# A linear-attention and channel-mixing kernel: the first stage rebuilt, with weights split earlier, the output gate by tanh, and running maxima spread in two parts

### What is the reference?

```python
def _attn_ref(q, k, v, i_gate, f_gate, o_gate) -> np.ndarray:      # batch, heads, seq, head_dim = 4, 8, 768, 40
    B, H, S, D = q.shape
    C = np.zeros((B, H, D, D), dtype=np.float32)
    n = np.zeros((B, H, D), dtype=np.float32)
    m = np.full((B, H), -1e+30, dtype=np.float32)
    y = np.zeros_like(q)
    for t in range(S):
        kt, vt, qt = (k[:, :, t], v[:, :, t], q[:, :, t])
        m_new = np.maximum(f_gate[:, :, t] + m, i_gate[:, :, t])
        f_stab = np.exp(f_gate[:, :, t] + m - m_new)
        i_stab = np.exp(i_gate[:, :, t] - m_new)
        m = m_new
        C = f_stab[:, :, None, None] * C + i_stab[:, :, None, None] * np.einsum('bhd,bhe->bhde', vt, kt)
        n = f_stab[:, :, None] * n + i_stab[:, :, None] * kt
        h_tilde = np.einsum('bhde,bhe->bhd', C, qt)
        nq = np.einsum('bhd,bhd->bh', n, qt)[:, :, None]
        denom = np.maximum(np.abs(nq), 1.0)
        o = 1.0 / (1.0 + np.exp(-o_gate[:, :, t]))
        y[:, :, t] = o * h_tilde / denom
    return y.astype(np.float32)
...
def _moe_ref(x, U, V, w_ch1, w_ch2) -> np.ndarray:
    xt = x.transpose(0, 2, 1)
    h = xt @ U @ V
    u = x + h.transpose(0, 2, 1)
    ch = np.maximum(u @ w_ch1, 0.0) @ w_ch2
    return (u + ch).astype(np.float32)
...
def reference(**kwargs):
    ...
    x = np.ascontiguousarray(attn_out.transpose(0, 2, 1, 3)).reshape(B, S, H * D)
    return _moe_ref(x=x, **moe_kwargs)   # U 768x32, V 32x768, w_ch1 320x1280, w_ch2 1280x320
```

### What was edited?

The raw w_ch1 lands in buffers that are idle in this stage (`g_max`, `out_sb`, `x_sb`) and is loaded early; w_ch2 is loaded in five pieces, and only the last two of eleven pieces are split inside the dense part. A split is now two steps, the high part on ScalarE and the low part on VectorE, which may stand apart in the order. The sigmoid is made as half of (1 + tanh(x/2)): ScalarE makes the tanh, VectorE adds the 1 in `finish` and doubles the denominator, and GpSimd scales y in place of the gate. The running maximum is split into a high part (ScalarE's copy to fp32r) and a low part (VectorE's subtraction), and one fp32r matmul with a column of two stacked identities adds them while it spreads them. VectorE takes the fades and the gains of batch 0 over from GpSimd. The order of the steps in the first stage and in the mixing of batch 0 is new.

```diff
-WARM = 512
+WARM = 4
...
+def split(i):
+    return [("split_hi", 0, i), ("split_lo", 0, i)]
...
+def first_mixing():
+    c = NC - 1
+    steps = [("scores", 1, 0), ("unturn", 0, c), ("combine", 0, c), ("z", 0, c - 1, c), ("fill", 0, 3)]
+    steps += [("weigh", 1, 0, 0), ("finish", 0, c), ("weigh", 1, 0, 1), ("z", 0, c, NC), ("fill", 0, 4)]
+    steps += [("wv", 1, 0), ("decay", 1, 1, 0)] + [("mix", 0, i) for i in range(TB)] + [("scores", 1, 1)]
+    steps += [("turn", 0, 0, 0), ("turn", 0, 0, 1), ("decay", 1, 1, 1), ("turn", 0, 0, 2), ("decay", 1, 1, 2)]
+    steps += [("fade", 1, 1), ("values", 1, 0), ("update", 1, 0), ("lift", 1, 0)]
+    steps += [("mix", 0, i) for i in range(TB, NC)]
+    return steps + [("grow", 1, 0), ("keep", 1, 1), ("wv", 1, 1), ("decay", 1, 1, 3), ("open", 1, 0)]
...
 def head_chunk(c):
+    if c == 0:
+        return [("values", 0, 0), ("lift", 0, 0), ("columns", 0), ("wv", 0, 0), ("scores", 0, 1), ("split_hi", 0, 0),
+                ("weigh", 0, 1, 0), ("weigh", 0, 1, 1), ("rows", 0, 2), ("update", 0, 0), ("grow", 0, 0),
+                ("open", 0, 0), ("split_lo", 0, 0), ("fade", 0, 1), ("keep", 0, 1), ("wv", 0, 1), ("copy_u", 0)]
     steps = []
     later = at_chunk(0, c + 1)
-    if c == 0:
-        return [("scores", 0, 1), ("values", 0, 0), ("lift", 0, 0), ("rows", 0, 2), ("open", 0, 0), ("columns", 0),
-                ("wv", 0, 0), ("fade", 0, 1), ("weigh", 0, 1, 0), ("weigh", 0, 1, 1), ("update", 0, 0), ("grow", 0, 0),
-                ("keep", 0, 1), ("wv", 0, 1), ("copy_u", 0)]
     for half in range(2):
         steps += on("decay", later, 2 * half) + on("decay", later, 2 * half + 1)
         steps += [("mask_probs", 0, c + 1, half)] if c < NC - 1 else []
+    hi, lo = zip(*[split(2 * c - 1 + i) for i in range(2)])
+    steps += hi[0:1] if 2 * c - 1 < HIND_PIECES.start else []
     steps += [("scores", 0, c + 1)] if c < NC - 1 else []
     steps += [("unturn", 0, c - 1), ("combine", 0, c - 1)]
+    steps += [("weigh", 0, c + 1, 0)] if c < NC - 1 else []
+    steps += [("finish", 0, c - 1)]
+    steps += [("weigh", 0, c + 1, 1)] if c < NC - 1 else []
     steps += [("z", 0, c - 2, c - 1)] if c > 1 else []
-    steps += [("inter", 0, c), ("values", 0, c), ("lift", 0, c), ("finish", 0, c - 1)]
+    steps += [("inter", 0, c), ("values", 0, c), ("lift", 0, c)]
+    steps += [("open", 0, 1)] if c == 2 else []
+    steps += [("split_v", 0)] if c == 3 else []
     if c < NC - 1:
-        steps += [("fade", 0, c + 1), ("weigh", 0, c + 1, 0), ("weigh", 0, c + 1, 1), ("update", 0, c), ("grow", 0, c)]
+        steps += [("update", 0, c), ("grow", 0, c), ("fade", 0, c + 1)]
+    steps += lo[0:1] if 2 * c - 1 < HIND_PIECES.start else []
     if c < NC - 2:
         steps += [("keep", 0, c + 1), ("wv", 0, c + 1)]
     steps += [("rows", 0, c + 2)] if c + 2 < NC else []
-    if c == 2:
-        steps += [("open", 0, 1), ("split_v", 0)]
-    if c >= 3:
-        steps += [("split_w", 0, 2 * c - 6), ("split_w", 0, 2 * c - 5)]
-    if c == NC - 1:
-        steps += [("open", 1, 0)] + [s for part in range(QUARTERS) for s in on("decay", at_chunk(0, c + 2), part)]
+    steps += [hi[1], lo[1]] if 2 * c < HIND_PIECES.start else []
...
+        w_up_raw = [g_max[:, :, :, :].rearrange("p i h t -> p (i h t)")[:, i * n:(i + 1) * n] for i in range(4)]
+        w_up_raw += [out_sb[:, :, :].rearrange("p i n -> p (i n)"), x_sb[:, NC - 2:NC].rearrange("p c n -> p (c n)")]
...
+            for i in range(KD):
+                load_w_up(i)
...
-            load_o(0, 0)
             load_qk(0, 2)
-            load_kv(0, 2)
             sp.wait_ge(fades_out, 16)
             sp.wait_ge(faded_cleared, 1)
             for c in range(1, 1 + FRING):
                 load_fade(0, c)
+            load_kv(0, 2)
+            load_o(0, 0)
+            for i in range(KD, UP_PIECES):
+                load_w_up(i)
...
                 elif kind == "grow" or kind == "values" and a[0] == NC - 1:
                     reload(b, a[0])
                     if (b, a[0]) == (0, 0):
+                        sp.dma_start(v_raw[:, :], v_mix).then_inc(v_in, 16)
                         sp.wait_ge(cols_turned, 4)
-                        sp.wait_ge(fades_out, 16)
-                        for i in range(KD):
-                            load_w_up(i)
+                        load_w_down(0)
                     elif (b, a[0]) == (0, 1):
-                        sp.dma_start(v_raw[:, :], v_mix).then_inc(v_in, 16)
-                        for i in range(KD, UP_PIECES):
-                            load_w_up(i)
+                        for i in range(1, NM // 2):
+                            load_w_down(i)
                     elif (b, a[0]) == (0, 2):
                         sp.wait_ge(rows_out, 16 * (B - 1))
+                        sp.wait_ge(w_split, 4)
...
             def scale(b, c):
-                pool.wait_ge(o_opened, 2 * b + 1 + c // OGRP)
                 pool.wait_ge(inv_made, b * NC + c + 1)
-                pool.tensor_tensor(o_sb[:, c], o_sb[:, c], den[:, :].unsqueeze(2).broadcast_to((P, H, D)),
-                                   ALU.mult).then_inc(scale_made, 1)
+                y = y_sb[:, :, 0:D]
+                pool.tensor_tensor(y, y, den[:, :].unsqueeze(2).broadcast_to((P, H, D)), ALU.mult
...
-            pool.wait_ge(gate_step, 9)
-            n = NC - 1
-            mx = run_max.rearrange("p (c t) -> p c t", t=P)
-            pool.tensor_tensor(decays_sb[:, n * P:2 * n * P].rearrange("p (c t) -> p c t", t=P),
-                               gate_g.rearrange("p (c t) -> p c t", t=P)[:, 0:n],
-                               mx[:, 0:n, P - 1:P].broadcast_to((BH, n, P)), ALU.subtract).then_inc(new_ready, 1)
...
+                act.activation(o, o, ACT.Tanh, scale=0.5).then_inc(o_opened, 1)
+            def spread_high(part, at):
+                act.wait_ge(gate_step, (5, 9)[part])
+                act.activation(spread[0:BH, at], run_max[:, at], ACT.Copy).then_inc(run_max_hi, 1)
...
             act.wait_ge(table_cleared, 1)
-            exp_table(1)
+            act.activation(table[:, 0:1], table[:, 1:2], ACT.Exp)
+            spread_high(0, slice(0, P))
             g_columns(0, slice(0, BH))
             for part in range(QUARTERS):
                 exp_decay(0, 0, part)
             g_columns(1, slice(BH, NC * BH))
+            spread_high(1, slice(P, 2 * P))
             old, new = (decays_sb[:, i * (NC - 1) * P:(i + 1) * (NC - 1) * P] for i in range(2))
             act.wait_ge(old_ready, 1)
             act.activation(old, old, ACT.Exp).then_inc(decays_made, 1)
-            exp_decay(0, 1, 0)
-            exp_decay(0, 1, 1)
+            for part in range(QUARTERS):
+                exp_decay(0, 1, part)
             act.wait_ge(new_ready, 1)
             act.activation(new, new, ACT.Exp).then_inc(decays_made, 1)
-            exp_decay(0, 1, 2)
-            exp_decay(0, 1, 3)
+            spread_high(1, slice(2 * P, S))
...
-                    exp_table(a[0])
...
             def fill(n, o):
                 for _ in range(n):
-                    pe.matmul(o, warm[:, 0:P], warm, start=True, stop=True)
+                    pe.matmul(o.rearrange("p (i t) -> p i t", i=WARM), warm,
+                              warm.unsqueeze(1).broadcast_to((P, WARM, P)), start=True, stop=True)
...
             def rows(b, c):
-                source = [run_max, run_max]
-                if c > 0:
+                pe.wait_ge(run_max_lo, min(c, 2) + 1)
+                if c == 0:
+                    pe.wait_ge(ones_made, 1)
+                else:
                     pe.wait_ge(decay_exp, QUARTERS * c)
-                if c > 1:
-                    pe.wait_ge(rows_copied, 16)
-                    source[1] = run_max_copy
-                for p, half in ROW_ORDER[c > 1]:
-                    base = LANES[half] if c > 1 else 0
-                    one = base + half * PAIRS + p
-                    made = pe.matmul(ps_mlp[half][:, p * P:(p + 1) * P],
-                                     ident[base:base + BH, one:one + 1].broadcast_to((BH, P)),
-                                     source[half][:, c * P:(c + 1) * P], start=True, stop=True)
-                    if p == PAIRS - 1:
-                        made.then_inc(rows_made, 1)
+                for half in range(2):
+                    for p in range(PAIRS):
+                        one = half * PAIRS + p
+                        made = pe.matmul(ps_mlp[half][:, p * P:(p + 1) * P],
+                                         pair_of_ones[:, one:one + 1].broadcast_to((2 * BH, P)),
+                                         spread[:, c * P:(c + 1) * P], start=True, stop=True)
+                    made.then_inc(rows_made, 1)
...
-            fill(4, ps_y[:, 0, :])
-            fill(1, ps_y[:, 1, :])
+            fill(1, ps_y[:, 0, :])
+            fill(5, ps_y[:, 1, :])
             pe.wait_ge(ident_in_sb, 16)
             pe.wait_ge(gate_step, 4)
             turn_g(range(1))
```

(43 more changed lines are left out.)

### What did one profiled run look like?

One profiled execution on the slowest core, in us unless ns is written; L12 is line 12 of the kernel. 1 busy time (PEld: TensorE's weight loads), 2 busy tenths in 40 slices (PEclk: granted clock), 3 DMA queues, 4 the chain that ended last, 5 costly groups with the idle time before them and its releaser, 6 DMA issues.

```text
span 400.2 us, 7734 instructions
## 1 busy us (share of the span) xinstructions
PE 373.5 (93%) x3148; PEld 338.5 (85%) x3148; DVE 184.1 (46%) x373; ACT 161.5 (40%) x374; POOL 100.5 (25%) x122
## 2 busy tenths in 40 slices
PE   7989587899799998999999998999999998999997
PEld 6777475699799996899999987899999977999996
DVE  6224687576542643363544435365335424432320
ACT  3362755555381573153454380154625111221310
POOL 4344573341422313041433013034141000000000
PEclk9999986999899999999999999999999999999999
DMA  6648966734137335233444444133310000001001
GB/s 184 174 133 283 311 183 210 275 108 125 52 113 231 108 96 167 65 131 115 125 137 139 146 133 152 54 106 88 113 52 2 0 18 34 2 0 34 16 8 43
DMA packets 23115, 44.68 MB, mean 112 GB/s; under 512 B 3000, under 2 KB 12840, under 8 KB 22952
## 3 DMA queue, kind: packets, MB, share of 16 engines
q1 hardware_dynamic: 23080, 44.19, 34.8%
HBM read 40.00 MB, written 4.09 MB: 110 GB/s over the span
## 4 chain that ended last, share of the span: by engine, by line
PE 85%; DVE 7%; ACT 4%; issue 3%; POOL 1%; POOLq 0%; DVEq 0%
PE ps_mlp L897 9%; PE ps_mlp L899 8%; PE ps_mlp L898 8%; PE ps_mlp L878 8%; PE ps_mlp L880 7%; PE ps_mlp L879 7%; PE ps_scores L762 7%; PE ps_y L778 6%; PE ps_mlp L884 3%; PE ps_mlp L883 3%; PE ps_mlp L843 3%; PE ps_y L793 3%; PE ps_mlp L737 3%; PE ps_y L802 2%; PE ps_mlp L864 2%
## 5 line engine op out<-in xcount | busy, mean ns | idle before, releaser
L897 PE MATMUL ps_mlp<-w_down_hi,h_hi 128*128 128x320 f32 x240 | 77.0, 321 | 2.6 <-DVE w_down_lo L1087 2.2
L898 PE MATMUL ps_mlp<-w_down_lo,h_hi 128*128 128x320 f32 x240 | 74.5, 310 | 0.0
L899 PE MATMUL ps_mlp<-w_down_hi,h_lo 128*128 128x320 f32 x240 | 74.4, 310 | 0.0
L1071 DVE SCALAR_TENSOR_TENSOR h_lo<-ps_mlp,h_hi 128x384 fp32r<-128x384 f32 x80 | 44.5, 556 | 64.2 <-ACT h_hi L662 64.2
L662 ACT ACTIVATE h_hi<-ps_mlp 128x384 fp32r<-128x384 f32 x80 | 39.1, 489 | 84.5 <-PE ps_mlp L884 84.5
L878 PE MATMUL ps_mlp<-ut_hi,w_up_hi 128*128 128x384 f32 x160 | 57.2, 357 | 1.0 <-DVE u_rows L1060 0.9
L880 PE MATMUL ps_mlp<-ut_hi,w_up_lo 128*128 128x384 f32 x160 | 53.8, 336 | 0.0
L879 PE MATMUL ps_mlp<-ut_lo,w_up_hi 128*128 128x384 f32 x160 | 53.8, 336 | 0.0
L897 PEld LDWEIGHTS ps_mlp<-w_down_hi,h_hi 128*128 128x128 f32 x240 | 45.6, 190 | 4.2 <-DVE w_down_lo L1087 2.5
L589 POOL TENSOR_TENSOR o_sb<-o_sb,den 128x320 f32<-128x320 f32 x24 | 17.4, 725 | 122.6 <-DVE den L1042 122.6
L898 PEld LDWEIGHTS ps_mlp<-w_down_lo,h_hi 128*128 128x128 f32 x240 | 45.7, 191 | 0.2
(11 more groups left out here) (83 smaller groups left out, 539.2 us busy)
## 6 DMA issues: line engine op xcount, KB each, us to landing
qk<-qk_heads SPq DMA_DIRECT2D x24, 448.0 KB, 4.5
g_max<-gate_rows SPq DMA_DIRECT2D x18, 512.0 KB, 3.7
kv<-kv_rows SPq DMA_DIRECT2D x24, 324.0 KB, 4.8
o_sb<-o_rows SPq DMA_DIRECT2D x8, 480.0 KB, 3.9
out<-out_sb SPq DMA_DIRECT2D x24, 160.0 KB, 1.8
faded<-state_decays SPq DMA_DIRECT2D x40, 80.0 KB
scratch<-w_up SPq DMA_DIRECT2D x6, 320.0 KB, 6.0
scratch<-w_down SPq DMA_DIRECT2D x1, 1600.0 KB, 6.5
```

Source lines behind the costliest of these rows:

```text
L897: pe.matmul(o, h_hi[:, m, ts], w_down_hi[:, m], start=(m == 0), stop=False)
L898: pe.matmul(o, h_hi[:, m, ts], w_down_lo[:, m], start=False, stop=False)
L899: last = pe.matmul(o, h_lo[:, m, ts], w_down_hi[:, m], start=False, stop=(m == NM - 1))
L1071: dve.scalar_tensor_tensor(out=h_lo[:, m], in0=bank(use, BT), scalar=0.0, in1=h_hi[:, m].bitcast(F32), op0=ALU.max, op1=ALU.subtract).then ...
```

### How fast was the old version?

| | us |
|---|---|
| time, median of 3 runs | 400.04 (398.52 to 404.85) |
| the profiled execution's own time | 401.91 |
| its span in the profile | 400.2 |
| TensorE matmul busy | 373.5 (93%) |
| VectorE busy | 184.1 (46%) |
| ScalarE busy | 161.5 (40%) |
| GpSimd busy | 100.5 (25%) |
| TensorE busy in 40 to 80 us | 30.4 of 40 |
| TensorE busy in 80 to 400.2 us | 307.1 of 320.2 |

### What was predicted before the run?

TensorE was taken to bound the dense stage after about 83 us, a chain of waits between TensorE, ScalarE and VectorE the part before. Terms: 5 + 5 + 5 + 2 + 1 - 2 = 16 us of 400, so 384 us, between 373 and 392.

### What happened to the run time?

The edit saved 2.4% of the run time.

| | before | after |
|---|---|---|
| median, us | 399.70 (398.52 to 404.85, 4 runs) | 389.19 (389.10 to 390.97, 4 runs) |
| span of the profiled execution, us | 400.2 | 387.5 |

The ratio is 0.9757, with a 95% interval of 0.9716 to 0.9799: 10.5 us are gone, where 16 were forecast. The ratios leave out executions over 1.5% above the fastest of the same kernel (here 404.85 us); the medians do not. The two profiled executions lie 12.7 us apart, since the one of the kernel before took 401.91 us, 2.2 us over its median.

A forecast was written before the change was run, and what follows sets the result against it.

The forecast's parts named there:

- The gain lies ahead of the dense stage and in its first block: After about 83 us TensorE bounds a dense stage and its matmuls stay; only earlier work and the first dense block can win.
- The tables go, 5.1 us in the first stage and 1 us later: Tanh shares the exp's table: four loads of 1.28 us leave the first stage's chain, 5.1 us; later stages give 1 us.
- One fp32r pass in place of two fp32 passes gives 5 us: Spreading the maxima ahead of the dense stage: eight passes for sixteen, about half of each block, less copy and subtraction: 5 us.
- Splitting w_ch2 ahead gives 5 us: First dense block: TensorE waits while the second product's weights are split; with all but two pieces split ahead, 5 us back.
- the clock drop behind the wait: After TensorE was busy 0.31 us of 102 to 104 us, it ran at a granted clock of 0.74 for 4 us.
- VectorE loses 2 us by the fades and pieces: Ahead of the dense stage, three more pieces are split and VectorE takes GpSimd's fades, leading the chain at 52-63 us: 2 us lost.
- Thirteen fewer fills in the mixing give 2 us: Thirteen fill matmuls fewer give 2 us of their 3.5, since they covered waits.

### Why the forecast came out on the right side, with a third of its gain missing

The main cause of the outcome is two things of about equal size. The first is a new start, the order of the steps in the first 25 us together with four fill matmuls (matmuls of no use, put in while TensorE waits) less: put alone into the kernel before, it took the time from 399.99 us (the runs beside it) to 396.03. The second is the tanh in place of the sigmoid, which needs no table loads: added to that it gave 391.65 us, and undone alone in the changed kernel it gave 393.10 against 389.19 (one of the four executions took 388.43). All else that the change does, the fp32r rows, the fades on VectorE, the early loads and splits, the fewer fills and the new order of the later chunks and the mixing, makes up the last 2.5 us (391.65 to 389.19).

- *The gain lies ahead of the dense stage and in its first block.* Right: the first dense matmul came 10.2 us sooner, the stretch from it to the first product with w_ch2 was 2.5 us shorter, and what follows took 296.5 us before and 296.45 after, each with one stretch of 3.4 us at half rate in it.
- *The tables go, 5.1 us in the first stage and 1 us later.* The mechanism was right, the size too large: 3.9 to 4.4 us in all, and not all of it by the way that was named. Added to the new start, the tanh brought the first dense matmul 1.9 us sooner, not 5.1; the other half came after the first product with w_ch2 as a stretch of 3.4 us at half rate that was no longer there, which the forecast had no term for. The four loads that the forecast counted were those in the chain of waits of the kernel before; with the sigmoid put back into the changed kernel only the opening at 38.5 us costs time ahead of the dense part. The first opening's loads would cost nothing there (the scores of chunk 2 at 21.70 us with them, 21.75 without), and the third opening was moved behind the first dense matmul. The loads of later openings were off the path: ScalarE is busy 13.5 us less after the first product with w_ch2, and that part is as long as before.
- *One fp32r pass in place of two fp32 passes gives 5 us.* This step failed in its size. Pass counts were halved, times were not: from chunk 2 on a block takes 1.95 us against 2.08 (0.24 us a pass in fp32r of 128 columns, 0.13 us in fp32 on alternating row groups). Only the blocks of chunks 0 and 1 shrank, from 3.76 and 3.78 us to 1.97, 3.6 us together, and the copy and the subtraction now stand ahead of them. With the fp32 rows put back the kernel took 389.61 us against 389.19: of the 5 us none was found, and up to 3 us could hide in the spread of the runs (387.34 to 392.39 us). What became of the 3.6 us stays open; the copy and the subtraction take some of them (in the changed kernel the block of chunk 1 waits 0.49 us for the subtraction), but the one trace with fp32 rows ran at full rate in its first 8 us and cannot say how much.
- *Splitting w_ch2 ahead gives 5 us.* This step failed too. The wait was 2.2 us of TensorE's time (busy 18.56 of 20.80 us), and it is gone, but the time did not fall by it: with all five pieces split late again the first dense matmul came 1.6 us sooner, the first product with w_ch2 0.5 us later, and the kernel took 386.72 us, 2.5 us less than the changed one. The forecast had taken in the clock drop behind the wait as a sure cost; with the wait back, that drop did not come in the trace of this kernel, while the changed kernel's own trace has a drop of the same length at 327 us. What the pieces cost where they now stand was not separated from the clock, which differs between the two traces.
- *VectorE loses 2 us by the fades and pieces.* Half right. For the fades no cost was found: with them back on GpSimd the kernel took 390.13 us, and the first scores of batch 1 came at 59.44 us against 59.32. The moved pieces do stand in VectorE's way twice, for 0.7 us at 47.9 and for 1.5 us at 54.3, each time with TensorE waiting for the copy of y behind them; whether the time would be shorter by that much is not shown.
- *Thirteen fewer fills in the mixing give 2 us.* Not tested by themselves. From the scores of batch 1 to the first dense matmul it takes 13.4 us in the changed kernel and 15.5 in the one with the new start and tanh alone, though the latter ran at full clock there; fewer fills and a new order differ in that stretch.
- *What the sum left out.* The new start, 4.0 us, had no term. The rows that tell it are in the profile before: fills ran on TensorE at 10.3 and 12.6 us after the maxima were ready at 9.2, and VectorE waited 10.2 us, once, for the turned decays. The fills alone put the block of chunk 1 at 14.13 us instead of 12.14.

So two terms of 5 us of which next to nothing was found were partly made good by one of 4 us that was missing. That was luck: without it the time would have been about 393 us (an estimate, 389.19 + 4.0), outside the stated range of 373 to 392.

### What carries over to other kernels?

A queue that is never idle can still be in the wrong order: look for fills that run past the moment when the next work's input is ready (here 2.0 us of them) and for the longest single wait on the other engines (here 10.2 us for five small transposes; 1.1 us came back by the order that ended it). Table loads cost only where ScalarE leads the chain; price each by its place, not by its count. Before counting passes, take from a row what a pass of that type and width costs, and when work is moved ahead of a wait, price it at the place it moves to. And before two single traces are compared, lay their half-rate stretches side by side: here they moved the marks as much as most of the edits.

### What did the runs show of the hardware?

- Short fp32r matmuls: eight of 128 columns took 1.95 us at the lower of the two levels of TensorE's clock, 1.9 ns a column, where the fills of 512 columns took 2.50 us for five, 1.0 ns a column. At the higher level the block took 1.10 us (43.01 us in the changed kernel) and fp32 rows 1.16 us.
- Fp32 matmuls with 32 rows took 3.78 us for sixteen when all lay on one row group and 2.08 us when they alternated between two, at the same level of the clock.
- VectorE's finish on 128x320 took 1.25 to 1.54 us while GpSimd ran an elementwise or masking operation beside it, and 0.49 us alone (27.62 us in the changed kernel). Moving the fades back to GpSimd took the first three finishes from 0.49 to 1.47 us, and GpSimd's update of the kept state from 1.58 to 2.31 us down to 0.97.
- TensorE came to its full rate at 28.4 to 39.8 us, by execution (three of the eight also had it for 3.4 us from about 5 us on), and then fell back to half (1.2 of 2.4 GHz) for stretches of 3.4 to 13.7 us, mostly after it had waited for other engines. Before that rise the clock row of a page can say 9 though the rate is half: in the changed kernel the scores take 2.08 us at 21.75 us and 1.16 us at 44.47. The same wait of 2.1 to 2.2 us before the first product with w_ch2 was followed by a drop in the kernel before and in that with the new start alone, and by none in that with the new start and tanh and in that with the splits late. Why was not settled. One stretch of 3.4 us in the dense part cost 1.3 to 2.2 us (296.3 to 296.5 us with one, 294.3 to 295.0 without), as much as several of the effects looked for here.
